# Later strides, half-step weight splits and ScalarE casts in a fused attention and two-FFN kernel

**Profiler page.** The page is one execution under the profiler, slowest core; times in us unless marked ns, Lnnn a source line. Parts: engine busy times, 40 slices in busy tenths (PEclk is TensorE's granted clock), DMA queues, the critical chain, the costliest instruction groups (busy, mean ns, idle before and its releaser), DMA issues.

```text
span 1154.4 us, 18184 instructions
## 1 busy us (share of the span) xinstructions
PE 1135.4 (98%) x6314; PEld 977.1 (85%) x6314; DVE 858.3 (74%) x1694; ACT 611.6 (53%) x1369; POOL 422.4 (37%) x379
## 2 busy tenths in 40 slices
PE   8799999999999999999999999999999999999998
PEld 5698989999988888888888888888888888888887
DVE  6577665666688888958889687979578887677663
ACT  5466666666644444744457454447444465444352
POOL 3778422222254463034550244620245511344300
PEclk9899999999999999999999999999999999999999
DMA  8776434455323422425224234224243233312231
GB/s 153 149 167 163 100 94 89 92 155 124 83 69 101 142 73 74 147 71 176 77 74 135 83 108 146 73 73 146 73 147 96 87 112 108 98 62 62 72 119 64
DMA packets 188658, 122.30 MB, mean 106 GB/s; under 512 B 107671, under 2 KB 160407, under 8 KB 188567
## 3 DMA queue, kind: packets, MB, share of 16 engines
q1 hardware_dynamic: 187344, 120.91, 37.7%
q10 hardware_dynamic: 1223, 0.23, 0.1%
HBM read 104.60 MB, written 16.52 MB: 105 GB/s over the span
## 4 chain that ended last, share of the span: by engine, by line
PE 92%; POOL 2%; DVE 2%; ACT 1%; DMA 1%; issue 1%; SPq 1%; ACTq 0%; DVEq 0%; POOLq 0%
PE psum L915 32%; PE psum L873 23%; PE psum L875 22%; PE psum L849 7%; PE psum L788 2%; PE psum L811 2%; PE psum L801 2%; PE psum L779 1%; PE psum L778 1%; POOL weights L615 1%; DMA arena_raw<-in_mem_k_dram 1%; PE psum L717 1%; DMA result<-in_moe_w_in_dram 0%; POOL weights L607 0%; ACT weights L1116 0%
## 5 line engine op out<-in xcount | busy, mean ns | idle before, releaser
L915 PE MATMUL psum<-weights 128*128 128x512 f32 (+1 forms) x1680 | 419.4, 385 | 0.2 <-ACT ffn L1060 0.2
L915 PEld LDWEIGHTS psum<-weights 128*128 128x128 f32 x1680 | 315.1, 188 | 59.2 <-ACT ffn L1060 0.5
L1421 DVE TENSOR_TENSOR arena_raw<-psum,arena_raw 128x512 f32<-128x512 f32 (+1 forms) x200 | 135.2, 676 | 99.9 <-PE psum L915 97.4
L875 PE MATMUL psum<-g_hi,weights 128*128 128x384 f32 (+1 forms) x640 | 181.4, 361 | 0.0
L627 POOL TENSOR_TENSOR arena_raw<-arena_raw 128x256 f32<-128x256 f32 x40 | 33.6, 840 | 385.2 <-DMA arena_raw<-in_moe_w_in_dram 229.2
L875 PEld LDWEIGHTS psum<-g_hi,weights 128*128 128x128 f32 x640 | 115.1, 188 | 9.7
L849 PE MATMUL psum<-arena,weights 128*128 128x384 f32 x576 | 121.9, 348 | 0.0
L658 POOL TENSOR_TENSOR arena_raw<-arena_raw,ffn 96x512 f32<-96x512 f32 x56 | 65.9, 1178 | 148.2 <-DVE ffn L1335 148.2
L620 POOL TENSOR_TENSOR weights<-arena_raw,weights 128x512 fp32r<-128x512 f32 x60 | 86.3, 1452 | 89.1 <-ACT weights L1091 89.0
L873 PE MATMUL psum<-weights,g_hi 128*128 128x512 f32 x384 | 118.2, 389 | 0.0
L875 PE MATMUL psum<-g_lo,weights 128*128 128x384 f32 (+1 forms) x320 | 113.4, 354 | 0.0
(11 more groups left out here) (124 smaller groups left out, 1969.6 us busy)
## 6 DMA issues: line engine op xcount, KB each, us to landing
arena_raw<-in_moe_w_out_dram SPq DMA_DIRECT2D x160, 256.0 KB, 4.0
arena_raw<-in_moe_w_in_dram SPq DMA_DIRECT2D x80, 256.0 KB, 3.1
arena_raw<-in_k_dram SPq DMA_DIRECT2D x31, 240.0 KB
arena_raw<-in_v_dram SPq DMA_DIRECT2D x30, 240.0 KB
arena_raw<-x_scratch SPq DMA_DIRECT2D x3, 2048.0 KB, 10.1
arena_raw<-in_q_dram SPq DMA_DIRECT2D x31, 192.0 KB
out_dram<-result SPq DMA_DIRECT2D x5, 1024.0 KB, 5.1
result<-in_moe_w_in_dram SPq DMA_DIRECT2D x16, 256.0 KB, 4.1
```

Of the source, the lines that this page charges most:

```text
L875: last = nc.tensor.matmul(acc[c][:, 0:n], w[:, piece], g, start=start, stop=stop)
L915: last = nc.tensor.matmul(bank_of[bank][:, 0:width(i)], w[:, k * P:(k + 1) * P], x[:, k, :], start=(k + t == 0), stop=(k == 1 and t == 2))
L1421: return nc.vector.tensor_tensor(to[:, 0:w], bank_of[bank][:, 0:w], other[:, 0:w], ALU.add)
```

**Starting point.**

| | before |
|---|---|
| time, median of 3 | 1154.55 us (1154.49 to 1154.99) |
| profiled execution, its time | 1156.27 us |
| its span | 1154.4 us |
| TensorE (PE) busy | 98% |
| VectorE (DVE), ScalarE (ACT), GpSimd (POOL) busy | 74%, 53%, 37% |
| share of PE in the chain that ended last | 92% |
| granted TensorE clock, 50 to 56 us, then 56 to 58 us | 0.50, 0.82 |
| granted TensorE clock, 60 us to the end | 1.00 |
| longest wait of PE on GpSimd (at 50.8 us) | 2.9 us |
| cast of one slice of w_in on GpSimd (L605) | 0.61 us |

**Reference program.**

```python
def _attn_ref(q, k, v, mem_k, mem_v):
    ...
        scores = scale * np.matmul(q_c, k_full.transpose(0, 1, 3, 2))
        scores = scores - np.max(scores, axis=-1, keepdims=True)
        a = np.exp(scores)
        a = a / (np.sum(a, axis=-1, keepdims=True) + 1e-09)
        out[:, :, c_start:c_end] = np.matmul(a, v_full)
...
def _moe_ref(x, w_in, w_out, s, b):
    h = x @ w_in
    r = np.maximum(h, 0.0)
    g = s * (r * r) + b
    return (g @ w_out).astype(np.float32)
...
def _moe2_ref(x, w_in, w_out):
    h = x @ w_in
    g = h * (1.0 / (1.0 + np.exp(-1.702 * h)))
    return (g @ w_out).astype(np.float32)
```

**Patch.** FIRST_PLACE goes from 24 to 34. GpSimd's splits of w_in stay at the start of a step and those of w_out move to its place 12; the casts of w_out from slice 3 on go from GpSimd to ScalarE, which makes that of slice f + 1 at place 12 of step f. ScalarE instead of GpSimd normalizes the first woven job. The copies of a tile's results move from place 0 to place 3 of their step. The first job's repeated calls in the loops are guarded away, GpSimd's sum for x2 goes from step 10 to 11, and some splits of VectorE in the last tile go from place 8 to 19.

```diff
--- before.py
+++ after.py
@@ -20,7 +20,7 @@
 EARLY = 3
 
 CAST = 2
-FIRST_PLACE, STRIDE = 24, 36
+FIRST_PLACE, STRIDE = 34, 36
 MASKED = -3.0e38
 
 
@@ -608,9 +608,6 @@
 
             def split_w_out(f):
                 raw = w_raw[:, w_slot(f), 1, :]
-                if f >= EARLY:
-                    pool.wait_ge(w_out_loaded[w_slot(f)], 16 * w_turn(f))
-                    nc.gpsimd.tensor_copy(wout_hi(f), raw).then_inc(w_hi_out, 1)
                 pool.wait_ge(w_hi_out, f + 1)
                 nc.gpsimd.tensor_tensor(wout_lo(f), raw, wout_hi(f).bitcast(F32), ALU.subtract).then_inc(w_out_ready, 1)
 
@@ -674,17 +671,17 @@
             split_w_in(2)
             for mm in range(M0):
                 for f in range(NF):
-                    if mm == 0 and f + EARLY < NF:
-                        split_w_in(f + EARLY)
-                    if mm == 0 and f + CAST < NF:
-                        split_w_out(f + CAST)
                     for pos in range(24 * (NF * mm + f), 24 * (NF * mm + f + 1)):
+                        if pos % 24 == 0 and mm == 0 and f + EARLY < NF:
+                            split_w_in(f + EARLY)
+                        if pos % 24 == 12 and mm == 0 and f + CAST < NF:
+                            split_w_out(f + CAST)
                         for half in range(2):
                             n = job_at(pos - 22 - 10 * half)
-                            if there(n):
+                            if there(n) and n > FIRST:
                                 normalize(n, half)
                     if mm == M0 - 1:
-                        if f == 10:
+                        if f == 11:
                             sum_x2(0)
                         if f == 12:
                             sum_rows(0)
@@ -1026,6 +1023,13 @@
                                      bias=exp_bias[:, n % 2, h:h + 1], accum_out=total[:, n % 2, h:h + 1]
                                      ).then_inc(exp_done, 1)
 
+            def normalize(n, half):
+                act.wait_ge(inv_ready, 2 * nth(n) - 1 + half)
+                for h in range(4 * half, 4 * half + 4):
+                    last = nc.scalar.activation(probs[:, n % 2, h, :], probs[:, n % 2, h, :], ACT.Copy,
+                                                scale=inv_total[:, n % 2, h:h + 1])
+                last.then_inc(probs_ready, 1)
+
             def copy_x_hi(n):
                 act.wait_ge(attended, nth(n))
                 x = bank_x[:, 0:HP * QT].rearrange("p (k t) -> p k t", k=HP)
@@ -1208,16 +1212,21 @@
             for h in range(4, 8):
                 exp(FIRST, h)
             split_w_out_hi(2)
+            normalize(FIRST, 0)
             act.wait_ge(table_loaded, 1)
             for mm in range(M0):
                 for f in range(2 if mm == 0 else 0, NF):
                     step = NF * mm + f
-                    if f == LAG and mm:
-                        copy_result(mm - 1, 0)
-                        copy_result(mm - 1, 2)
                     for place in range(24):
+                        if step == 2 and place == 22:
+                            normalize(FIRST, 1)
+                        if place == 3 and f == LAG and mm:
+                            copy_result(mm - 1, 0)
+                            copy_result(mm - 1, 2)
                         if place == 12:
                             nonlinear(mm, f)
+                            if mm == 0 and f + 1 < NF:
+                                split_w_out_hi(f + 1)
                         attention_at(24 * step + place)
                         if place == 0:
                             split_g_hi((step - 1) // NF, (step - 1) % NF)
@@ -1360,14 +1369,14 @@
                     copy_pT(n - 1, 0)
                 for hp, late in enumerate((6, 8, 13, 16)):
                     n = job_at(place - late)
-                    if there(n):
+                    if there(n) and n > FIRST:
                         mask_and_max(n, hp)
                 n = job_at(place - 18)
                 if there(n - 1):
                     copy_pT(n - 1, 1)
                 for half in range(2):
                     n = job_at(place - 20 - 10 * half)
-                    if there(n):
+                    if there(n) and (half or n > FIRST):
                         invert(n, half)
 
             def gate(mm, f):
@@ -1529,12 +1538,13 @@
                 for f in range(2 if mm == 0 else 0, NF):
                     step = NF * mm + f
                     for place in range(24):
-                        if place == 0 and f == LAG and mm:
+                        if place == 3 and f == LAG and mm:
                             copy_result(mm - 1, 1)
                             copy_result(mm - 1, 3)
                         attention_at(24 * step + place)
                         if place == 8:
                             split_g_lo((step - 1) // NF, (step - 1) % NF)
+                        if place == 19:
                             if mm == M0 - 1:
                                 if f in X2_STEPS:
                                     split_x2_lo(0, X2_STEPS[f])
```

**Effect.** Slower: a run takes 5.5% more time than it did.

| | before | after |
|---|---|---|
| time, median | 1154.77 us (4 runs, 1154.49 to 1155.9) | 1218.23 us (4 runs, 1217.17 to 1218.84) |
| ratio, 95% interval | | 1.0547 [1.0528, 1.0565] |
| profiled execution, its span | 1156.27, 1154.4 us | 1217.17, 1215.4 us |
| PE busy | 1135.4 us | 1160.9 us |
| mean granted TensorE clock | 0.997 | 0.980 |

The account below looks back on a forecast made before the run. The prediction took TensorE as all but gapless from place 48 on, so only its waits count. From 1154.5 us, less 9 credit, plus 23 for GpSimd's order and 4 for the clock, came 1172.5; it predicted 1172 us, range 1160 to 1181.

Parts of the forecast that it names:

- the first mechanism: Jobs 5 to 11: GpSimd meets each w_out split one step before ScalarE's cast, delaying normalizes listed between; together 23 us.
- the three waits of the result copies: TensorE's waits on VectorE's result copies, 3.0 us, to be lifted by moving those copies behind three matmuls.
- the step that it took for granted: From place 48 on, TensorE is all but gapless, so only its waits count; no size of its own.
- 5.9 us of older waits: Transposes of probabilities held by GpSimd, 5.9 us, which the change can lift.
- the forecast pattern: GpSimd waits every two jobs: jobs 5, 7, 9 at 3.5 us, jobs 6, 8, 10 at 3.4, job 11 at 2.
- The clock: Waits of 3 us should halve TensorE's clock for a while: 1 us for each of three to five, say 4.
- one old gap: TensorE's longest old wait, 2.9 us at 50.8 us, left its clock at 0.50 until about 56.4: some 1.5 us more.
- The credit: Lifted TensorE waits and their clock cost, through ScalarE doing the first job ahead of need and later result copies: 9 us.
- The other side: Slack takes up GpSimd's lag, normalizes arrive in time, only the credit is left: 1146 us; chance 0.12 of over 0.2% faster.

**Why the prediction was wrong.**

The forecast was 1172 us (1160 to 1181) and the kernel took 1218.23 us. The direction and the first mechanism held; the sum lacked one cause altogether and had another too small.

**Main cause: the places at 10 and 22 of a step.** With FIRST_PLACE at 34 and a stride of 36, jobs begin at place 10 or 22 of a 24-place step, where before they began at 0 or 12. ScalarE's copy of a job's attended values, three places on, then comes at place 13 or 1, behind the Relu of place 12 or the high part of g of place 0. Both wait for matmuls that TensorE runs after the scores, so the copy stands 2.2 us behind its data, VectorE's list starts late, and TensorE waits about 1 us in each job, 28 times. With GpSimd's splits of w_out moved to the step in which ScalarE makes the cast, and only the places moved between 24 and 34, the kernel took 1148.7 and 1186.9 us: 38.2 us. Making that one copy two places sooner took 34.5 us off the second (1152.41 us), and beginning at 36, later still but at place 12 or 0, took 1151.51 us. With GpSimd's order as changed, moving the places alone back to 24 took the kernel from 1218.23 to 1172.36 us. The prediction's sum has no term for this. It used the new places only to work out when GpSimd's normalizes were due. It never laid the other engines' lists over the step at the new places, and said nothing of VectorE beyond the three waits of the result copies. What failed is the step that it took for granted: that TensorE stays all but gapless where GpSimd's normalizes are in time. In its place stand 43 waits on VectorE, 19.5 us, where the three old ones had been 3.0 us.

**GpSimd's order: right, in place and nearly in size.** The step was that GpSimd meets the split of a w_out slice one step before ScalarE casts it and holds up every normalize behind it, for 23 us in jobs 5 to 11, while 5.9 us of older waits go. The trace after has 25.2 us of such waits, ten of them, all up to 163 us, in the forecast pattern: 3.2 to 4.0 us for jobs 5, 7 and 9 in two waits each, 3.8 to 3.9 us for jobs 6, 8 and 10, 2.6 us for job 11. The chain shows Relu, cast, subtraction, normalize in that order. Moving the split one step later in GpSimd's list, with the casts left on ScalarE, took all of them away: from 1218.23 to 1186.9 us, and from 1172.36 to 1148.7 us with the places at 24.

**The clock: named, but sized too small.** The prediction put the half clock at 4 us, as three to five waits of 1 us each. In the changed kernel the granted clock fell to 0.50 behind waits on GpSimd six times up to 160 us. PE's busy time times the missing share of the clock, in windows of 1 us, gives about 2.8 us for each fall and 17 us together, four times the forecast. With the places at 24 and GpSimd's order as changed the same working gives 12.2 us over the kernel, against 1.7 us with the splits of w_out in the cast's own step; PE's busy time was 1145.4 against 1133.5 us. The price came from one old gap, and that gap was misread. The prediction says that the wait of 2.9 us at 50.8 us left the clock at 0.50. The windows before show that the clock was down already when this wait began, behind a stretch with other gaps (a wait of 2.0 us on GpSimd ends at 48.9 us):

```profile
48.00:50.00 2.00, 1.13 (x9) 1.16 (x10) 0.58 (x2) 0.09 (x2) 1.92 (x3) 0.98 0.87 221
50.00:52.00 2.00, 0.83 (x3) 0.32 (x1) 0.82 (x8) 1.96 (x8) 1.92 (x3) 0.50 0.01 4
```

Nor did each wait lower it: the last of the ten, 2.6 us up to 163 us, has no second one close behind it, and the clock stayed at 1.00. Of the changed kernel's 25.5 us of extra busy time 18.3 us are clock by this estimate; about 7 us are left, as refill behind waits.

**The credit: about right in sum, with one part misread.** The prediction gave 9 us for the first job's normalize on ScalarE, the lifted waits and the later result copies. With the places back at 24 and the splits of w_out in the cast's own step the kernel was 7.2 us faster than before (ratio 0.9935 [0.992, 0.995]). The 5.9 us of old waits on GpSimd are gone there. But of the 3.0 us of old waits on VectorE, which the prediction put down to the result copies, only one of 1.05 us, at 156 us, stands behind such copies. The other two, at 305 and 324 us, stand behind splits, and one of 1.5 us at 316 us is left. A wait on ScalarE's copies ahead of the scores grew from 2.1 to 3.4 us. So the casts on ScalarE did no harm that the time shows: what made the kernel slower were two positions in the lists.

**The other side.** The strongest way to a faster kernel was that slack takes up GpSimd's lag. It did not: ten waits came, up to 3.9 us long.

**What to carry to other kernels.**

When work is woven into a periodic loop, a shift of its start is a shift of its phase: lay every engine's list over the loop's period at the new phase, and look for an instruction that now stands behind one that waits for later work of the engine it feeds. A wait moved between two in-order engines has to stand in the same turn on both; one turn apart, everything behind it is a turn late. Price a wait of the bound engine with what follows it too, the clock and the refill, and take that price from several waits, not from one; look first whether the clock fell behind that wait or ahead of it.

**What the runs showed of the hardware.**

A wait costs TensorE more than its length even where the clock is nearly full. With the splits of w_out in the cast's own step and the places at 34 the mean granted clock was 0.996 and the waits on VectorE 28.0 us. The busy time was 1147.6 us, against 1133.5 us with the places at 24, where 1.5 us of such waits were left. Of these 14.1 us about 3 us are clock (4.8 against 1.7 us by the working above). The other 11 us agree with 54 waits at 0.22 us each, by which four transposes took longer behind a wait (0.55 against 0.33 us). In the changed kernel the clock stood at 0.50 from 64 to 68 us although TensorE was busy for 3.42 of these 4 us; it was full again at 70 us. Ten matmuls took 3.25 us at 0.50 and 1.76 us at the full clock.
